# First norms in halves and earlier, first weight splits on VectorE, and c_swap loads behind the inverse's loads

## What was changed

The load and the sums of tile 0's rows are made in two halves. The sums and norms of tile 1 stand ahead of tile 0's substitution on VectorE, and `scale_v(0)` behind it. The low parts of weight pieces 2 to 7 are made by VectorE, one piece ahead of `sums(2)` and five in the half steps of tile 0's feed-forward, and GpSimd goes from solve to solve. The first plan has its steps from `kk_odd` on two half steps earlier, and `norms` one. In SyncE's order the blocks of chunks 2 and 3 go out before and between the loads of tile 0's inverse, several loads move behind them, and in the loop `load_swapped` stands behind `store_f` and `load_inverse`.

```diff
-FIRST_PLAN = Plan(1, 10, 13, 15, 18, 21, 23, 26, 27, 28, 29)
+FIRST_PLAN = Plan(1, 8, 11, 13, 16, 19, 21, 24, 25, 26, 28)
@@ SyncE, prologue
-            load_v(0)
-            sp.wait_ge(s.qa_zero, 1)
-            load_q(0)
+            sp.dma_start(rows_of[1][:], kn[1]).then_inc(s.rows_in1, 16)
             sp.wait_ge(s.cg_ready, 1)
             store_blocks(0, BLOCKS, s.b0_stored)
             sp.wait_ge(s.cg_ready, 2)
             store_blocks(1, BLOCKS[:2], s.b0_stored)
             load_blocks(0)
+            load_v(0)
+            sp.wait_ge(s.qa_zero, 1)
+            load_q(0)
             load_swapped(0)
-            sp.dma_start(rows_of[1][:], kn[1]).then_inc(s.rows_in1, 16)
...
             load_k(1)
-            load_v(1)
             load_ob(0)
             load_ob(1)
             sp.wait_ge(s.fz_zero, 2)
+            sp.wait_ge(s.cg_ready, 3)
+            store_blocks(2, BLOCKS, s.b_stored)
             load_f1(0)
             load_fz(0, [1])
             load_f1(1)
             load_fz(1)
+            sp.wait_ge(s.cg_ready, 4)
+            store_blocks(3, BLOCKS, s.b_stored)
+            load_blocks(1)
+            store_beside(2, s.o_stored)
+            store_beside(3, s.o_stored)
+            load_v(1)
+            load_piece(2)
             sp.dma_start(rows_of[2][:], kn[2]).then_inc(s.rows_in2, 16)
-            load_piece(2)
-            for c in (2, 3):
-                sp.wait_ge(s.cg_ready, c + 1)
-                store_blocks(c, BLOCKS, s.b_stored)
-                store_beside(c, s.o_stored)
-            load_blocks(1)
@@ SyncE, loop over the tiles
                     load_q(cb + 1)
                     load_kn(cb + 1)
-                    if i + 3 <= LAST:
-                        load_swapped(i + 3)
                     store_f(g)
                     load_inverse(cb + 1)
                     load_inverse(cb + 2)
+                    if i + 3 <= LAST:
+                        load_swapped(i + 3)
@@ GpSimd
-            for i in range(3):
+            for i in range(POOL_LOW):            # POOL_LOW = 2
                 split_low(i)
-            solve(1)
-            for i in range(3, FIRST_WB):
-                split_low(i)
-            for g in range(2, CYCLES):
+            for g in range(1, CYCLES):
                 solve(g)
@@ VectorE
+            def first_sums():
+                for c, landed in enumerate((s.rows_in0, s.rows_late0)):
+                    part = rows_of[0][:, units(c), :]
+                    dve.wait_ge(landed, 16)
+                    link(nc.vector.tensor_tensor(part, part, part, ALU.mult))
+                    nc.vector.reduce_sum(d.ssq[:, unit_cols(c)], part, AX_X).then_inc(s.ssq_ready, 1)
...
+            def split_low(i):
+                for n, (raw_t, hi, lo) in enumerate(pieces[i][1]):
+                    dve.wait_ge(s.wt_hi, his_before(i) + n + 1)
+                    ins = nc.vector.tensor_tensor(lo, raw_t, hi.bitcast(F32), ALU.subtract)
+                ins.then_inc(s.wt_dve, 1)
...
-            sums(0)
+            first_sums()
             dve.wait_ge(s.beta_in, 16)
             norms(0)
             take_kk(0, 0)
             take_kk(1, 2)
-            scale_v(0)
+            sums(1)
+            norms(1)
             dve.wait_ge(s.solb_in, 16)
             substitute(dve, ...)
-            sums(1)
-            norms(1)
             take_kk(2, 4)
             take_kk(3, 6)
+            scale_v(0)
...
             take_fd(1)
+            split_low(2)
             sums(2)
             norms(2)
...
                 if n < UPS:
                     attention(i, 2 * f + 1)
+                if i == 0 and 1 <= f <= FIRST_WB - START_HI:
+                    split_low(START_HI + f - 1)
@@ ScalarE
-            act.dma_start(rows_of[0][:], kn[0]).then_inc(s.rows_in0, 16)
+            for c, landed in enumerate((s.rows_in0, s.rows_late0)):
+                act.dma_start(rows_of[0][:, units(c), :], kn[0, :, units(c), :]).then_inc(landed, 16)
...
+            root(1)
             split_high(0)
             act.wait_ge(s.solved, 1)
...
             split_high(1)
-            root(1)
```

More of the change, by code:

```diff
@@ L205, in build @@
     START_HI = 3
+    POOL_LOW = 2
     def his_before(i):
@@ L218, in build @@
             "units_ready kz_zero kt_zero kg_zero qa_zero fz_zero nz_zero sw_zero mask_ready "
-            "beta_in rows_in0 rows_in1 rows_in2 rows_in ssq_ready root_ready norm_link c_ready cs_in "
+            "beta_in rows_in0 rows_late0 rows_in1 rows_in2 rows_in ssq_ready root_ready norm_link c_ready cs_in "
             "kz_in kt1_in kt2_in kt3_in kg_in q_in kn_in v_in fz_in0 fz_in1 ob_in0 ob_in1 f1_in0 f1_in1 "
@@ L223, in build @@
             "raw_in0 raw_in1 raw_in2 raw_in3 raw_in4 raw_in5 raw_in6 raw_in7 raw_wb0 raw_wb1 raw_wb2 raw_wb3 raw_wb4 raw_wb5 raw_wo0 raw_wo1 "
-            "wt_hi wt_ready x2_in x_hi x_ready h_done relu_ready sq_ready sqhi_ready sqlo_ready acc_used x2_done x2_dve x2_act x2_stored "
+            "wt_hi wt_ready wt_dve x2_in x_hi x_ready h_done relu_ready sq_ready sqhi_ready sqlo_ready acc_used x2_done x2_dve x2_act x2_stored "
             "br_done a2_ready ab_ready h_ready hhi_ready hlo_ready o_done o_ready o_out0 o_out1"
@@ L233, in build, with whole @@
         ph, px, po = bank[:, 3, :], bank[:, 0:3, :], bank[:, 6:8, :]
+        def whole(i):
+            if POOL_LOW <= i < FIRST_WB:
+                return s.wt_dve, i - POOL_LOW + 1
+            return s.wt_ready, i + 1 if i < POOL_LOW else i + 1 - (FIRST_WB - POOL_LOW)
         def pb(f):
@@ L769, in up @@
                 if i == 0 and f % FC == 0:
-                    pe.wait_ge(s.wt_ready, 2 * (f // FC) + 1)
+                    pe.wait_ge(*whole(2 * (f // FC)))
                 if n > 0:
@@ L785, in down @@
                 if i == 0 and f % FC == 0:
-                    pe.wait_ge(s.wt_ready, 2 * (f // FC) + 2)
+                    pe.wait_ge(*whole(2 * (f // FC) + 1))
                 pe.wait_ge(s.sqlo_ready, n + 1)
@@ L819, in pass_two @@
                     if i == 0:
-                        pe.wait_ge(s.wt_ready, FIRST_WB + f + 1)
+                        pe.wait_ge(*whole(FIRST_WB + f))
                     for j in range(BR):
@@ L830, in pass_two @@
                 if i == 0:
-                    pe.wait_ge(s.wt_ready, NPIECES)
+                    pe.wait_ge(*whole(NPIECES - 1))
                 def out_of(t, fs):
@@ L1052, in root @@
                 sl = slice(i * UNITS, (i + 1) * UNITS)
-                act.wait_ge(s.ssq_ready, i + 1)
+                act.wait_ge(s.ssq_ready, i + 2)
                 nc.scalar.activation(d.norm_all[:, sl], d.ssq[:, sl], ACT.Sqrt).then_inc(s.root_ready, 1)
```

## The computation

```
k_n = k / (norm(k) + 1e-6)
for t in range(768):                     # 4 batches, 8 heads, head size 48
    y[t]  = q[t] @ state
    v_old = k_n[t] @ state
    state = state + beta[t] * outer(k_n[t], v[t] - v_old)
x = y as [3072, 384]
x = relu(x @ w_in) ** 2 @ w_out          # 384 -> 2048 -> 384
h = max(x @ w1, x @ w2, x @ w3)          # 384 -> 768
out = h @ w_out2                         # 768 -> 384
```

## Baseline

| what | value |
|---|---|
| median of 3 runs | 942.2 us |
| the profiled execution: its own time | 940.67 us |
| span of that profile | 938.9 us |
| PE busy | 850.2 us (91%) |
| DVE, ACT, POOL busy | 430.7, 266.0, 284.4 us |
| mean granted TensorE clock | 0.953 |
| first feed-forward matmul starts (L73) | 92.38 us |
| PE idle ahead of `kk` (L609) until kg landed, 196 to 420 us | 17.6 us in 3 waits, longest 6.3 |
| DVE low part of a 128x512 tile (L1019), mean | 804 ns |
| POOL copy that ends a solve (L117), first of five starts | 115.6 us |

### Its profile

How to read it: one execution, slowest core, us unless ns; L and a number is a source line. 1 busy time by engine, 2 the same in 40 slices (tenths; PEclk the granted TensorE clock), 3 DMA queues, 4 the chain that set the end, 5 groups by cost and what they waited for, 6 DMA issues and landing times.

```text
span 938.9 us, 20933 instructions
## 1 busy us (share of the span) xinstructions
PE 850.2 (91%) x9148; PEld 723.4 (77%) x9148; DVE 430.7 (46%) x641; ACT 266.0 (28%) x465; POOL 284.4 (30%) x390
## 2 busy tenths in 40 slices
PE   1265979969998999979999999999999999999998
PEld 1265758858886788768888888887888989898988
DVE  5965536754665356626445534434313232323231
ACT  2131622223233232322233234542211222221221
POOL 3148898815920394129500000820000000000000
PEclk9756979998999899979999999999999999999999
DMA  7988773264324532352252143012020202020000
GB/s 160 240 163 187 145 163 98 65 142 109 89 59 101 132 103 60 84 133 52 61 107 69 37 119 109 1 51 67 1 68 1 68 1 68 0 68 1 34 1 34
DMA packets 130828, 76.28 MB, mean 81 GB/s; under 512 B 96816, under 2 KB 112688, under 8 KB 130736
## 3 DMA queue, kind: packets, MB, share of 16 engines
q1 hardware_dynamic: 128096, 72.74, 31.9%
q10 hardware_dynamic: 2640, 2.20, 0.8%
HBM read 53.18 MB, written 20.45 MB: 78 GB/s over the span
## 4 chain that ended last, share of the span: by engine, by line
PE 78%; SPq 5%; DVE 5%; DMA 5%; POOL 4%; issue 2%; ACT 0%; ACTq 0%; DVEq 0%
PE psum L73 23%; PE psum L74 22%; PE psum L77 22%; POOL sol_tmp L108 2%; PE psum L709 2%; POOL sol_f L114 2%; PE psum L624 2%; DMA dram_f<-sol_f 2%; SPq L395 2%; PE psum L716 1%; PE psum L640 1%; DMA kg<-in_kT 1%; PE psum L695 1%; PE psum L636 1%; DVE sol_f L114 1%
## 5 line engine op out<-in xcount | busy, mean ns | idle before, releaser
L1014 DVE TENSOR_TENSOR sq<-relu 128x512 f32<-128x512 f32 x96 | 79.0, 823 | 150.8 <-ACT relu L1156 150.6
L77 PE MATMUL psum<-x_lo,wb 128*128 128x512 f32 x324 | 126.1, 389 | 0.0
L74 PE MATMUL psum<-x_hi,wb 128*128 128x512 f32 x324 | 126.1, 389 | 0.0
L73 PE MATMUL psum<-x_hi,wb 128*128 128x512 f32 x324 | 126.0, 389 | 0.0
L73 PE MATMUL psum<-x_hi,win 128*128 128x512 f32 x288 | 116.2, 404 | 4.8 <-ACT x_hi L1146 3.5
L108 POOL TENSOR_TENSOR sol_tmp<-sol_b,sol_f 128x31 f32<-128x31 f32 (+15 forms) x155 | 95.3, 615 | 75.3 <-DMA sol_b<-dram_b 63.4
L73 PE MATMUL psum<-sq_hi,wout 128*128 128x512 f32 x288 | 117.1, 407 | 1.0 <-DVE sq_lo L1019 1.0
L1156 ACT ACTIVATE relu<-psum 128x512 f32<-128x512 f32 x96 | 57.4, 598 | 212.8 <-PE psum L77 212.7
L77 PE MATMUL psum<-x_lo,win 128*128 128x512 f32 x288 | 113.2, 393 | 2.3 <-DVE x_lo L1003 2.3
L74 PE MATMUL psum<-sq_hi,wout 128*128 128x512 f32 x288 | 114.7, 398 | 0.0
L77 PE MATMUL psum<-sq_lo,wout 128*128 128x512 f32 x288 | 114.6, 398 | 0.0
(11 more groups left out here) (99 smaller groups left out, 1205.4 us busy)
## 6 DMA issues: line engine op xcount, KB each, us to landing
kz<-in_kT SPq DMA_DIRECT2D x24, 192.0 KB, 3.4
v_t<-in_vn SPq DMA_DIRECT2D x12, 384.0 KB, 3.2
qa<-in_qT SPq DMA_DIRECT2D x24, 192.0 KB, 4.0
nz<-in_kn SPq DMA_DIRECT2D x24, 192.0 KB, 4.3
x2T<-x SPq DMA_DIRECT2D x6, 768.0 KB, 4.1
x_raw<-x2T SPq DMA_DIRECT2D x6, 768.0 KB, 4.8
out_dram<-o_t SPq DMA_DIRECT2D x24, 192.0 KB, 1.9
raw_wb<-in_w SPq DMA_DIRECT2D x18, 192.0 KB, 4.4
```

The lines of the kernel that those rows point to most:

```text
L73: nc.tensor.matmul(out, lhs_hi, rhs_hi, start=first, stop=False)
L74: nc.tensor.matmul(out, lhs_lo, rhs_hi, start=False, stop=False)
L77: return nc.tensor.matmul(out, lhs_hi, rhs_lo, start=False, stop=last)
L1014: nc.vector.tensor_tensor(d.sq[:], d.relu[:], d.relu[:], ALU.mult).then_inc(s.sq_ready, 1)
```

## A guess before measuring

TensorE was taken to bound the kernel once the feed-forward runs, busy 850 of 939 us. 942 - 25 - 6 - 2 + 3 = 912, rounded down to 911 us for the clock won at the first wait; range 901 to 925.

## On the chip

Change in run time: -3.1%.

| | before | after |
|---|---|---|
| median of 4 runs each, same chip | 942.78 us (940.51 to 945.15) | 913.36 us (912.78 to 913.83) |
| ratio after to before, 95% interval | | 0.9687 (0.9662 to 0.9713) |
| span of the profiled execution | 938.9 us | 912.0 us |
| mean granted TensorE clock | 0.953 | 0.968 |

A forecast was written before the change was run, and what follows sets the result against it.

The forecast's parts named there:

- The tile borders: Three tile borders where TensorE waits for keys: with c_swap last all three waits should go, 17.6 + 7 = about 25 us.
- the low clock: Behind the tile borders' waits: clock 0.76 for 10 us, some 2.4 us lost at the second border; 7 us taken for three.
- the store waits for a solve that is over well before: SyncE at the tile borders: with c_swap last, the solved tile's store waits only for an already finished solve; all three waits go.
- The wait for tile 1's inverse: TensorE's 7.9 us wait in the feed-forward: earlier blocks end the solve about as much earlier; counted as 6 us won.
- splits on VectorE: Tile 0's steps: 21 low parts, 17 us of VectorE work, mostly fitting in its idle time; 3 us charged as loss.
- its end would set the wait: Tile 1's solve ends at 104 instead of 116 us, TensorE arrives about 4 us of work sooner; 6 us counted.
- The prologue: Before the feed-forward: halved rows and moved v and q loads 1 us, earlier q load for chunk 1 about 1 to 2; counted 2.

## Review

### Why the prediction was right, and where its sum was not

**The measured outcome** (942.8 to 913.4 us) has one main cause: the c_swap loads no longer stand ahead of the store of the solved tile in SyncE's order. Before, they waited for norms that were made near the end of each tile's feed-forward, and the store, the inverse's loads and the next keys' load waited behind them, for 17.6 us of TensorE's time over three tile borders. With only this move made in the kernel before, it took 925.5 us; with only this move taken out of the kernel after, it took 938.7 us. So it is worth 17.7 us by itself (0.0188 of 942) and 24.6 us beside the rest (0.9948 less 0.9687). The rest of the change is worth 4.9 us by itself, so some 7 of the 29.4 us come only with both.

**The tile borders, said to give 25 us** (17.6 of waits and 7 for the low clock behind them): right in mechanism, 4 to 5 us short in size. Between the two profiled executions they gave 11.4, 8.8 and 9.4 us, 29.6 together. (They are measured between SyncE's loads of v for a chunk, each of which goes out when the attention has done the chunk before.) The term that was too small is the low clock: the 7 us were taken from the second border, where it had cost least. The windows before, behind the first and the third border (length, busy us of PE, PEld, DVE, ACT, POOL, then clock and DMA):

```profile
212.00:222.00 10.00, 10.00 (x84) 7.91 (x79) 2.88 (x5) 3.04 (x5) 0.86 (x3) 0.69 0.65 146
404.00:416.00 12.00, 12.00 (x154) 10.18 (x155) 3.56 (x4) 2.45 (x5) 0.80 (x2) 0.63 0.63 156
```

With the 0.76 over 10 us behind the second border that is 3.1 + 2.4 + 4.4 = 9.9 us lost, an estimate from these three windows, and the clock was below 1.00 in the windows of the borders themselves too. Two of the borders are the move alone: 8.9 and 10.0 us in the kernel with nothing else changed, of which the stretch behind gave 2.2 back. The first is not. With the move alone it gave 2.2 us, with all the rest and not the move 3.0 (88.86 us from chunk 3 to 5, less the 4.1 us of work put there, against 87.72), with both 11.4. The prediction's step "the store waits for a solve that is over well before" holds there only with the rest of the change, a condition that it did not name. With the move alone the solve of tile 2 ended at 191.07 us and the store went at 191.09, and the c_swap loads, now between the inverse's loads and the keys', took 2.6 us more of what was won. With the whole change GpSimd ended that solve at 180.2 us, and the first border was open. The traces show why it ended earlier. Before, the blocks of tile 2 were asked for at 132.9 us and took 3.4 us, but GpSimd, with the low parts of five weight pieces behind its first solve, began the second only at 141.7; after, it sat idle and began at 134.65, as the blocks came. With those low parts back on GpSimd it began at 133.1 us all the same, since its first solve was over earlier. So the earlier first solve is enough for it; whether the low parts' leaving GpSimd would also do it beside a late first solve was not run.

**The low clock.** Behind a wait the feed-forward's matmuls of 128x512 start 0.43 us apart for some microseconds and 0.23 us apart after that; with the borders' waits gone the granted clock in the windows there is 1.00, and it is back to 0.83 and 0.72 at the first border when the c_swap loads are put back. The Trainium skill, TensorE: Matmul & The Clock Gate, "Wait — 56ns, not 53.3ns?", gives 426.7 ns at 1.2 GHz and 215.7 ns at 2.4 GHz for N = 512; the trace agrees with the first, and its steps at the full clock, 0.228 us, are some 12 ns longer than the second.

**The wait for tile 1's inverse, said to give 6 us, less 3 for splits on VectorE:** 2.1 us came between the first feed-forward matmul and the load of v of chunk 3 (43.8 us before; 37.6 us and 4.1 us of work moved out after). In the kernel with only the c_swap loads put back, with the same code up to there, it was 4.6 us (35.1 after the start), so the 3 us forecast lie within what executions differ by. The mechanism went another way than forecast. The blocks came back early, the first solve beginning at 62.8 and not at 71.2 us, and it ended 9.9 us earlier, with its last copy at 105.7 and not at 115.6 us. The step that failed is that its end would set the wait. SyncE had the stores of the next key blocks in hand and they were slow. Timeline of SyncE in the kernel after:

```profile
105.31 6.45 SPq L359 DMA_DIRECT2D dram_b<-cg  x4
111.80 2.63 SPq L364 DMA_DIRECT2D dram_o<-cg  x2
114.48 0.49 SPq L406 DMA_DIRECT2D dram_n<-sol_b  x1
```

Four issues that take 2.1 us elsewhere took 6.45 us, with two weight pieces and the keys under way beside them (that these are what held the issues was read from the order of events, and not tested), and the solve that was over at 108.2 us was stored at 114.5, only 3.1 us earlier than before. In the kernel before the same slow issues (6.57 us from 100.9 on) lay under a solve that was still running. They also began 4.4 us later after the change, because the blocks that they store come from the feed-forward stretch's first key product and that stretch began late; in the kernel whose feed-forward began at 92.0 us they began at 101.3, and the solved tile went out at 109.1, 2.1 us behind its solve. Within that stretch the earlier steps of the first plan bought nothing: with them taken out the time was 913.3 us. Nor did the splits on VectorE, neither gain nor the charged loss: with five of six pieces' low parts back on GpSimd it was 912.8 us.

**The prologue, said to give 2 us:** this step of the prediction failed, with the wrong sign. The first feed-forward matmul came 4.7 us later between the two profiles (97.09, not 92.38 us); in the four profiled kernels with the change's prologue it lies between 95.2 and 97.5 us, in the two with the old one at 92.4 and 94.3, so the loss is between 1 and 5 us. The prediction counted the halved rows (the first key blocks did go out 0.8 us earlier) and missed two queues. The load of weight piece 2 moved behind other work and was split from 71.1 us on, not from 62.6, with ScalarE idle for 11.7 us and its copies for tile 0 waiting behind that split: the product of keys and state that needs one of them (`k_s` of chunk 1) ran at 75.2 and not at 70.8 us. And the low parts of piece 2 went ahead of the sums on VectorE, so that a square root on ScalarE, and a copy behind it that had its input, waited 3 us longer. With those low parts behind the sums the feed-forward began at 92.0 us, 3 of the 5 us by this edit and 2 by what differed in that execution before it, and the kernel took 910.6 us. Loading the piece earlier as well gave 914.8 us, since the load of v and the first solve were then late instead.

**The sum.** Forecast 25 + 6 + 2 - 3 = 30 us; measured between the profiles 29.6 + 2.1 - 4.7 = 27.0 of 26.9 us, and 29.4 in the medians. The borders were under-rated by 4.6 us, the prologue was off by 6.7 us with the wrong sign, and the inverse's wait with the splits by 0.9. That the sum came within 3 us is in part luck: the two large errors have opposite signs.

**What stays open.** Whether the low parts behind the norms make the kernel faster than 913.4 us, or only moved within its spread, was not settled. What of the change besides the move makes the first border's gain was narrowed down and not isolated: with the low parts back on GpSimd (912.8 us) and with the first plan of before (913.3 us) nothing was lost, which leaves the new order of the prologue. The halved rows, and the sums of tile 1 ahead of the first solve, were not run by themselves.

### What to carry to other kernels

In an engine that issues DMAs in one fixed order, look for the issue that waits for the latest producer and ask what stands behind it: here twelve small loads that nobody needed for a whole tile held back a store whose data had lain ready for 25 us at one border. When such a wait is taken out, look at once for the next one that ends at nearly the same time; at one border of three the solve ended only 5 us ahead of the old store, and 9 of 11 us came only when it was made earlier too. An operation moved to an idle engine still has a place in that engine's order, and what stands behind it there, on the other engines too, is what it costs.

### What was not expected of the hardware

The issue of a DMA by SyncE is not a fixed cost: the stores of 64 KB blocks take 0.5 us each as a rule, and up to 3.2 us each while two weight pieces and the keys were under way (four in 6.45 us at 105 us, landing 7.8 us after issue). What holds them was not tested, and busy DMA engines alone are not it: before the change four such issues took 2.20 us at 205.7 us, in a window with a DMA share of 0.87, and the window of the slow ones has 0.88. The prologue of unchanged code is not fixed to better than 2 us either: the same instructions reached the feed-forward at 92.38 and at 94.28 us in two profiled executions, and the second was 3.3 us behind at the v of chunk 3. From the v of chunk 11 on, where no DMA is waited for, four kernels agree within 0.1 us over 433 us.
